# SBUF placement of TensorE's operands at coarse multiples, in attention followed by two mixtures of experts

**Profile.** The page is one execution under the profiler, slowest core; times in us unless marked ns, Lnnn a source line. Parts: engine busy times, 40 slices in busy tenths (PEclk is TensorE's granted clock), DMA queues, the critical chain, the costliest instruction groups (busy, mean ns, idle before and its releaser), DMA issues.

```text
span 905.3 us, 16398 instructions
## 1 busy us (share of the span) xinstructions
PE 866.2 (96%) x5049; PEld 712.1 (79%) x5050; DVE 574.8 (63%) x1722; ACT 404.8 (45%) x709; POOL 293.6 (32%) x459
## 2 busy tenths in 40 slices
PE   7999999999997999999999999969999999999995
PEld 6788777677777788888888888758888888888884
DVE  7777888888865675748488757426652264426643
ACT  3555655555551552526256535205551254324541
POOL 7444445545444423223223233131122121222120
PEclk9999999999997999999999999979999999999998
DMA  4443443554513754435265534216652162516100
GB/s 143 118 119 112 127 117 114 166 150 119 148 58 101 289 175 143 156 106 186 67 222 177 173 129 160 85 33 215 218 189 93 36 225 68 191 40 220 48 24 24
DMA packets 59244, 119.63 MB, mean 132 GB/s; under 512 B 11934, under 2 KB 20638, under 8 KB 59204
## 3 DMA queue, kind: packets, MB, share of 16 engines
q1 hardware_dynamic: 49620, 96.93, 33.4%
q0 software_dynamic: 9440, 22.18, 7.7%
q10 hardware_dynamic: 144, 0.04, 0.0%
HBM read 104.13 MB, written 17.99 MB: 135 GB/s over the span
## 4 chain that ended last, share of the span: by engine, by line
PE 81%; DVE 10%; issue 3%; DMA 2%; POOL 1%; SPq 1%; ACT 0%; POOLq 0%; DVEq 0%; ACTq 0%
PE ps L639 27%; PE ps L610 26%; PE ps L445 8%; PE ps L432 5%; PE ps L440 4%; DVE ps L871 3%; PE ps L450 2%; PE ps L403 2%; PE ps L481 2%; PE ps L404 1%; PE ps L415 1%; PE ps L416 1%; DVE kA L844 1%; DVE hot L1032 1%; DVE kA L832 1%
## 5 line engine op out<-in xcount | busy, mean ns | idle before, releaser
L1092 DVE TENSOR_TENSOR wlo<-stage,whi 128x1024 fp32r<-128x1024 f32 x136 | 160.0, 1221 | 34.2 <-ACT whi L706 32.7
L706 ACT CAST whi<-stage 128x1024 fp32r<-128x1024 f32 x136 | 133.6, 1054 | 0.0
L773 ACT ACTIVATE h_s<-ps 128x512 f32<-128x512 f32 x44 | 26.4, 599 | 222.4 <-PE ps L610 222.4
L432 PE MATMUL ps<-probT,v_s 128*65 128x448 f32 (+4 forms) x384 | 103.3, 391 | 4.9 <-POOL probT L1302 4.9
L639 PE MATMUL ps<-whi,hT_hi 128*128 128x512 f32 x352 | 99.7, 405 | 0.0
L610 PE MATMUL ps<-whi,xT_hi 128*128 128x512 f32 x352 | 96.3, 396 | 3.0 <-DVE xT_lo L1198 3.0
L639 PE MATMUL ps<-whi,hT_lo 128*128 128x512 f32 x352 | 99.0, 403 | 0.0
L610 PE MATMUL ps<-whi,xT_lo 128*128 128x512 f32 x352 | 96.0, 395 | 0.0
L610 PE MATMUL ps<-wlo,xT_hi 128*128 128x512 f32 x352 | 95.6, 394 | 0.0
L639 PE MATMUL ps<-wlo,hT_hi 128*128 128x512 f32 x352 | 94.8, 391 | 0.0
L871 DVE CUSTOM_DVE_ANT_0 ps<-ps,maskf 128x576 f32<-128x576 f32 (+4 forms) x160 | 75.1, 510 | 17.4 <-PE ps L404 16.1
(11 more groups left out here) (224 smaller groups left out, 1628.7 us busy)
## 6 DMA issues: line engine op xcount, KB each, us to landing
stage<-in_moe_w SPq DMA_DIRECT2D x128, 512.0 KB, 4.4
q_raw<-in_q SPq DMA_DIRECT2D x64, 144.0 KB, 3.9
k_raw<-in_k SPq DMA_DIRECT2D x64, 144.0 KB, 3.1
v_s<-in_v SPq DMA_DIRECT2D x32, 162.5 KB, 2.3
x<-o_rows SPq DMA_DIRECT2D x8, 512.0 KB
kB<-cum_hl SPq DMA_DIRECT2D x64, 2.2 KB, 1.7
table<-entry POOLq DMA_INDIRECT x44, 2.8
table<-tinit SPq DMA_DIRECT2D x2, 288.0 KB
```

What stands on the lines that cost most here:

```text
L432: mm = pe.matmul(ps[0:D + 1, OT_AT + lo:OT_AT + hi], v_s[h % 3][:, t, :], probT[:, col:col + hi - lo], start=(t == 0), stop=(t == QT - 1 o ...
L706: act.copy(whi[b][:, c, :], stage[:, c, :]).then_inc(w_hi[c], 1)
L773: act.activation(h_s[:, 0:512], h_ps[0], ACT.Relu).then_inc(h_relu[0], 1)
L1092: dve.tensor_tensor(wlo[b][:, c, :], stage[:, c, :], whi[b][:, c, :].bitcast(F32), ALU.subtract).then_inc(w_lo[c], 1)
```

**Starting point.**

- Time, median of 3 runs: 907.14 us (904.95 to 907.73)
- Profiled execution: its own time, its span: 906.93 us, 905.3 us
- PE busy: 866.2 us, 96%
- PEld (weight loads) busy: 712.1 us, 79%
- DVE busy: 574.8 us, 63%
- ACT busy: 404.8 us, 45%
- POOL busy: 293.6 us, 32%
- Mean granted TensorE clock: 0.984 of full
- Chain that ended last, share of PE: 81% (L639 27%, L610 26%)

**Reference program.**

```python
# attention: 4 batches, 8 heads, 576 rows, 64 columns a head
scores = scale * q @ k.T + decay            # causal, decay from cumsum(log f)
attn = softmax(scores)
x = (attn @ v)                              # laid out as 2304 tokens x 512
# two mixtures of 8 experts, top 1; w1 is 512x1024, w2 1024x512 for each expert
for e in range(E):                          # first with gates by cosine, then with x @ w_gate
    h = np.maximum(x[mask] @ w1[e], 0.0)
    out[mask] = gate_w[mask, None] * (h @ w2[e])
```

**Change tried.** Every tensor that TensorE reads gets an alignment. `stage`, `whi` and `wlo` start at multiples of 2048 bytes; the attention operands, xg, xT, h_s, hT and y_s at multiples of 256; v_s, o_t and i_emb at multiples of 64. v_s is placed later among its neighbours. No instruction is added, removed or reordered.

```diff
--- before.py
+++ after.py
@@ -17,6 +17,8 @@
 MASKED = 1.0e9
 LARGE = 3.0e38
 OOB = 1 << 20
+LINE = 256
+WIDE = 2048
 
 
 def attention_moe_moe(nc, q_t, k_t, v_p, f, emb_t, tau, w1a, w2a, wg, w1b, w2b, out):
@@ -53,8 +55,8 @@
     tab = [nc.dram_tensor(f"table{m}", (E * TOK, 4), I32, kind="Internal").ap() for m in range(2)]
 
     with ExitStack() as ctx:
-        def sb(name, shape, dt=F32):
-            return ctx.enter_context(nc.sbuf_tensor(name, shape, dt))
+        def sb(name, shape, dt=F32, align=32):
+            return ctx.enter_context(nc.sbuf_tensor(name, shape, dt, align_bytes=align))
 
         def sem(name):
             return ctx.enter_context(nc.semaphore(name))
@@ -120,35 +122,35 @@
         gate_s = sb("gate_s", [P, 1])
         least = sb("least", [P, E], I32)
 
-        stage = sb("stage", [P, CH, CW])
-        whi0 = sb("whi0", [P, CH, CW], F32R)
-        wlo0 = sb("wlo0", [P, CH, CW], F32R)
+        stage = sb("stage", [P, CH, CW], align=WIDE)
+        whi0 = sb("whi0", [P, CH, CW], F32R, align=WIDE)
+        wlo0 = sb("wlo0", [P, CH, CW], F32R, align=WIDE)
 
         attention = ExitStack()
 
-        def asb(name, shape, dt=F32):
-            return attention.enter_context(nc.sbuf_tensor(name, shape, dt))
-
-        cum_hl = asb("cum_hl", [HEADS, 2, S], F32R)
-        q_raw = [asb(f"q_raw{a}", [2 * D, S]) for a in range(2)]
-        k_raw = [asb(f"k_raw{a}", [2 * D, S]) for a in range(2)]
-        v_s = [asb(f"v_s{a}", [P, QT, D + 1]) for a in range(3)]
-
-        qA = [asb(f"qA{a}", [2 * D, S], F32R) for a in range(3)]
-        kA = [asb(f"kA{a}", [2 * D, SP_], F32R) for a in range(3)]
-
-        qB = [asb(f"qB{a}", [P, S], F32R) for a in range(3)]
-        kB = [asb(f"kB{a}", [P, SP_], F32R) for a in range(3)]
+        def asb(name, shape, dt=F32, align=32):
+            return attention.enter_context(nc.sbuf_tensor(name, shape, dt, align_bytes=align))
+
+        cum_hl = asb("cum_hl", [HEADS, 2, S], F32R, align=LINE)
+        q_raw = [asb(f"q_raw{a}", [2 * D, S], align=LINE) for a in range(2)]
+        k_raw = [asb(f"k_raw{a}", [2 * D, S], align=LINE) for a in range(2)]
+
+        qA = [asb(f"qA{a}", [2 * D, S], F32R, align=LINE) for a in range(3)]
+        kA = [asb(f"kA{a}", [2 * D, SP_], F32R, align=LINE) for a in range(3)]
+
+        qB = [asb(f"qB{a}", [P, S], F32R, align=LINE) for a in range(3)]
+        kB = [asb(f"kB{a}", [P, SP_], F32R, align=LINE) for a in range(3)]
         CUM, ROW = D, 96
         SPLIT_AT = list(range(HEADS - 2 * CH + 1, HEADS, 2))
 
         PT_AT = [sum(S - t * P for t in range(kt)) for kt in range(QT)]
-        probT = asb("probT", [P, PT_AT[-1] + LR])
-        maskf = asb("maskf", [P, S])
+        probT = asb("probT", [P, PT_AT[-1] + LR], align=LINE)
+        maskf = asb("maskf", [P, S], align=LINE)
+        v_s = [asb(f"v_s{a}", [P, QT, D + 1], align=LINE // 4) for a in range(3)]
         smin = asb("smin", [P, QT], F32R)
-        o_t = asb("o_t", [D + 1, SP_])
+        o_t = asb("o_t", [D + 1, SP_], align=LINE // 4)
         o_rows = [asb(f"o_rows{a}", [P, QT, DM]) for a in range(2)]
-        i_emb = asb("i_emb", [D + 1, H, BW])
+        i_emb = asb("i_emb", [D + 1, H, BW], align=LINE // 4)
         sq_j = asb("sq_j", [P, QT, D])
 
         cum, logf, ones_row = o_rows[1][0:HEADS, 0:2].rearrange("p t c -> p (t c)")[:, 0:S], \
@@ -163,8 +165,8 @@
 
         attention.close()
 
-        whi1 = sb("whi1", [P, CH, CW], F32R)
-        wlo1 = sb("wlo1", [P, CH, CW], F32R)
+        whi1 = sb("whi1", [P, CH, CW], F32R, align=WIDE)
+        wlo1 = sb("wlo1", [P, CH, CW], F32R, align=WIDE)
         whi, wlo = [whi0, whi1], [wlo0, wlo1]
 
         ent_tab = [sb(f"ent_tab{b}", [P, SPP * 4], I32) for b in range(2)]
@@ -172,13 +174,13 @@
         ent_mid = sb("ent_mid", [P, 4], I32)
         ent_cur = sb("ent_cur", [P, 4], I32)
         ent_rt = sb("ent_rt", [P, 4], I32)
-        xg = sb("xg", [P, DM])
-        xT_hi = sb("xT_hi", [P, DM], F32R)
-        xT_lo = sb("xT_lo", [P, DM], F32R)
-        h_s = sb("h_s", [P, FF])
-        hT_hi = sb("hT_hi", [P, FF], F32R)
-        hT_lo = sb("hT_lo", [P, FF], F32R)
-        y_s = sb("y_s", [P, DM])
+        xg = sb("xg", [P, DM], align=LINE)
+        xT_hi = sb("xT_hi", [P, DM], F32R, align=LINE)
+        xT_lo = sb("xT_lo", [P, DM], F32R, align=LINE)
+        h_s = sb("h_s", [P, FF], align=LINE)
+        hT_hi = sb("hT_hi", [P, FF], F32R, align=LINE)
+        hT_lo = sb("hT_lo", [P, FF], F32R, align=LINE)
+        y_s = sb("y_s", [P, DM], align=LINE)
         y_idx = sb("y_idx", [P, 1], I32)
 
         ps = ctx.enter_context(nc.psum_tensor("ps", [P, 8 * 512], F32))
```

**Estimate beforehand.** The prediction took TensorE alone to bound the expert stages. It summed the change's effect to about zero, took 2 us off 907 for the chance of a little, and predicted 905 us, range 881 to 911.

**Outcome.** The kernel needs nearly the same time, 0.48% less.

| | before | after |
|---|---|---|
| Time, median of 8 runs each | 906.44 us (903.88 to 907.73) | 902.23 us (900.28 to 905.71) |
| Ratio | | 0.9952, 95% interval 0.9936 to 0.9968 |
| Span of the profiled execution | 905.3 us | 901.4 us |
| Mean granted TensorE clock | 0.984 | 0.981 |

The change makes the kernel 4.2 us faster, 0.48%. The instructions and their order are the same.

A forecast was written before the change was run, and what follows sets the result against it.

The forecast's parts named there:

- The bound: Expert stages: TensorE alone bounds, matmuls without idle time; DVE's split (1221 ns) and ACT's (1054 ns) could vary without moving the end.
- The case held likeliest: Whole kernel: time within 0.3% of the time before, chance 0.47.
- the chance of a little: Whole kernel: 2 us taken off the 907 for a possible small gain, beside a sum of about zero.
- a surplus that addresses don't touch: Expert matmuls: 16 ns beyond the columns in each of 2,112, 34 us in all, claimed fixed per matmul and weight load.
- The wrong operand: Expert stages: staged weights lie 1,152 bytes past a multiple of 2,048; each half-row read crosses one, and none will afterwards.
- The strongest way to a gain: Both stages: reads off a coarse boundary pay the surplus; recovering half gives 890 us, all 873; faster by over 0.3%: 0.40.
- The way to slower: Weight reads and streamed reads now starting at equal offsets collide; 2 ns in each matmul gives 911 us; slower: 0.13.

**Why the prediction came out as it did.**

The main cause of the gain: before the change, the tokens that TensorE loads (xT, hT) lay 192 bytes past a multiple of 256 in SBUF, while the weights that it streams at the same time lay on one. The change puts both on one, and the mean distance from one 512-column matmul to the next falls from 229.2 ns (5.50 us for 24) to 226.7 (5.44) in the first expert layer and from 230.4 to 228.8 in the second. Over the 2,112 matmuls of 44 tiles that is 3.7 of the 4.2 us, by the tiles' medians. Moving the tokens alone gave a ratio of 0.9944 (0.9926 to 0.9962), moving the weights alone 1.0002 (0.9986 to 1.0017). And moving the weights to 192 as well, with the tokens left at 192, gave 5.45 us for 24 and a ratio of 0.9969 (0.9954 to 0.9984). So in the expert layers it is the offset between loaded and streamed operand that counts, and not the coarse boundary as such.

The levels, with the streamed operand's offset, then the loaded one's, in bytes past a multiple of 256:

| streamed | loaded | 24 matmuls, first layer | ns each | 
|---|---|---|---|
| 0 | 0 | 5.44 us | 226.7 |
| 192 | 192 | 5.45 us | 227.1 |
| 0 | 192 | 5.50 us | 229.2 |
| 0 | 128 | 5.58 us | 232.5 |
| 0 | 32 | 5.60 us | 233.3 |

In the second layer the loaded operand at 0, 192, 64 and 96, with the streamed one at 0, gives 5.49, 5.53, 5.61 and 5.64 us.

The second layer gains less because its first spacings don't gain. By the starts of single matmuls in the trace, second expert stage, the spacings 8 to 23 of its 24 matmuls fall from 228.8 to 226.7 ns in the mean, exactly as in the first layer, while the spacings 2 to 7, right behind the transposes, are 230.7 ns before and 230.4 after.

Point by point:

- **The bound.** That TensorE alone bounds the tiles of the expert stages, and that the split by DVE and ACT doesn't matter, was right: the split kept its 1221 ns, and the gain came out of matmuls that follow each other without idle time.
- **The predicted time** of 905 us lay 2.8 us above the 902.23 measured, inside the range of 881 to 911. The case held likeliest, no difference beyond 0.3%, was not the one that came: it is 0.48% faster, which had been given 0.40. The time came out near because the effect is small, and not because the argument held: the sum itself was zero, its main step failed, and the 2 us subtracted for "the chance of a little" came from no row.
- **The step that failed** is that the 16 ns which a matmul takes beyond its columns is "a surplus that addresses don't touch". Of these 16 ns, 2.5 went away with a move of addresses in the first layer and 1.7 in the second; some 13 to 15 ns stayed in the best placement. The argument compared attention, at other offsets, with the expert stages. It could not decide. The times of single matmuls there were read to 10 ns, coarser than the effect. And in attention the tensors that are loaded and streamed share one offset, 96 before and 0 after, so the change left their offsets to each other as they were. (They are not all equal: the streamed pieces that begin at column 288 lie 1,152 bytes further, 128 past the loaded slice modulo 256, before and after.)
- **The wrong operand.** The prediction looked at the streamed weights crossing a multiple of 2,048 bytes. Placed at such multiples alone they brought nothing. It also gave their place as 1,152 past 2,048, by adding up the buffers ahead; the first buffer starts at 16,512 and not at zero, so it was 1,280, which is a multiple of 256.
- **The strongest way to a gain** named a coarse boundary in both stages alike, worth 34 us if all the surplus went. The direction came, through another mechanism and with a ninth of the size: 3.7 us by the tiles.
- **The way to slower** had reads "that now start at equal offsets" collide. Equal offsets are the cheap case (0 and 192 were tried); unequal ones cost up to 6.6 ns a matmul, and with xT at 32 and hT at 96 past 256 a single run took 917.51 us against a median of 907.02.

The Trainium skill, TensorE: Matmul & The Clock Gate, section "Step-by-step: what each phase is for", says that loading the next weights does not take read bandwidth from the running matmul, as TensorE has two read ports into SBUF. By that rule no relative placement would show. This case's traces disagree, at the level of 1 to 3%: by 2.5 ns a matmul at 192 bytes apart and 6.6 at 32. The same page of the Trainium skill, section "Back-to-back issue gap", gives about 216 ns for 512 columns as the isolated gap between matmuls; the best mean seen here, with a load for each matmul, is 226.7.

What stays open: why the cost is graded as it is (192 apart 2.5 ns, 128 apart 5.8, 32 apart 6.6; the last two from one run each), why the first spacings behind the transposes don't gain, and whether attention's shorter matmuls feel the offset at all. With q's operands 64 bytes off k's, attention got through the same 1,153 matmuls in 175 us. Streamed weights off a multiple of 256 with the tokens on one, and equal offsets other than 0 and 192, were not tried.

**What to carry to other kernels.**

Where TensorE streams without idle time and each matmul brings its own load, give the loaded and the streamed operand the same offset modulo 256 bytes. On multiples of 256 that costs only padding, and here it was worth 0.7 to 1.1% of a matmul's time. Read real addresses from the allocator instead of adding up buffers, and read small effects from 24 matmuls in the chain, where 0.06 us is plain, while single runs of one kernel spread over 4 to 6 us. A change that shifts the SBUF layout by some odd bytes can move such a kernel without a reason in its code: here from 0.5% faster to 1.2% slower.

**What the runs showed of the hardware.**

- The spacing of back-to-back 512-column matmuls on fp32r operands at full granted clock depends on where the loaded slice lies against the streamed one, modulo 256 bytes: 226.7 ns at equal offsets of 0, 227.1 with both at 192, and 229.2, 232.5 and 233.3 ns at 192, 128 and 32 apart (first layer, means of 24). In the second layer, by its spacings 8 to 23, it is 226.7 ns at equal offsets of 0 and 228.8, 233.3 and 234.1 ns at 192, 64 and 96 apart.
- 512 columns, one a cycle at the 2.4 GHz level, are 213.3 ns; 13 ns a matmul remained at the best placement, and no run here touched them.
- Of the transposes of 128x128, 12 took 1.41 us with h_s and xg at 192 and at 0 past 256. This doesn't show that they are free of the effect: `ident`, their streamed operand, lay 128 past 256 each time, so the two never had equal offsets.
- Starting the streamed rows at 1,280 or at 0 past a multiple of 2,048 made no difference: 5.50 us for 24 either way.
